# Windowed attention with two feed-forward layers: probabilities turned by a diagonal of reciprocal sums

**Profiler page.** The page is one execution under the profiler, slowest core; times in us unless marked ns, Lnnn a source line. Parts: engine busy times, 40 slices in busy tenths (PEclk is TensorE's granted clock), DMA queues, the critical chain, the costliest instruction groups (busy, mean ns, idle before and its releaser), DMA issues.

```text
span 548.2 us, 9478 instructions
## 1 busy us (share of the span) xinstructions
PE 519.6 (95%) x3109; PEld 437.4 (80%) x3109; DVE 430.3 (78%) x941; ACT 289.2 (53%) x645; POOL 101.9 (19%) x189
## 2 busy tenths in 40 slices
PE   3887999999999999999999999999999999999996
PEld 2666788888777788777899889888888988988895
DVE  5776988997889897778879758868976976976773
ACT  3686686688878778676576434324311522532210
POOL 6302012222302323144324040040040021000000
PEclk9988999999999999999999999999999999999999
DMA  7994144384434344001030201200020120100014
GB/s 183 251 242 117 40 127 133 83 250 129 124 113 136 101 133 142 2 0 40 1 117 0 74 6 39 78 1 14 26 77 0 39 77 0 38 0 1 1 57 173
DMA packets 25314, 43.34 MB, mean 79 GB/s; under 512 B 2876, under 2 KB 12104, under 8 KB 25272
## 3 DMA queue, kind: packets, MB, share of 16 engines
q1 hardware_dynamic: 24960, 42.81, 27.0%
q10 hardware_dynamic: 312, 0.01, 0.0%
HBM read 37.56 MB, written 5.24 MB: 78 GB/s over the span
## 4 chain that ended last, share of the span: by engine, by line
PE 71%; DVE 17%; ACT 5%; issue 4%; POOL 1%; DMA 1%; ACTq 0%; DVEq 0%; SPq 0%
PE hidden L503 8%; PE hidden L504 8%; PE hidden L505 8%; PE y_acc L503 3%; PE y_acc L505 3%; PE y_acc L504 3%; PE mixed L1684 3%; PE scores_a L503 3%; PE scores_a L504 3%; PE scores_a L505 3%; PE turned L1669 3%; DVE ln_lo L1317 2%; PE scores_b L503 2%; PE scores_b L505 2%; PE scores_b L504 2%
## 5 line engine op out<-in xcount | busy, mean ns | idle before, releaser
L919 ACT ACTIVATE pair_act_hi<-gate 128x512 fp32r<-128x512 f32 x20 | 12.7, 633 | 90.0 <-DVE gate L1431 90.0
L1446 DVE TENSOR_TENSOR out_acc<-hidden,out_acc 128x512 f32<-128x512 f32 x60 | 41.4, 690 | 14.2 <-PE hidden L505 12.8
L503 PE MATMUL hidden<-in_hi,xt_hi 128*128 128x512 f32 x96 | 42.5, 443 | 4.9 <-DVE xt_lo L1266 4.5
L791 ACT ACTIVATE probs<-logits,neg_max 128x232 f32<-128x232 f32 x96 | 45.8, 483 | 0.7 <-DVE neg_max L1239 0.6
L800 ACT ACTIVATE probs_t<-turned 116x512 f32<-116x512 f32 x44 | 26.3, 598 | 37.6 <-PE turned L1669 37.5
L503 PE MATMUL y_acc<-out_hi,ln_hi 128*128 128x512 f32 x96 | 39.8, 414 | 0.0
L781 ACT ACTIVATE qk_hi<-qk_raw 128x720 fp32r<-128x720 f32 (+1 forms) x48 | 34.7, 725 | 9.0 <-PE scores_b L1646 6.7
L505 PE MATMUL hidden<-in_hi,xt_lo 128*128 128x512 f32 x96 | 38.7, 403 | 0.0
L504 PE MATMUL hidden<-in_lo,xt_hi 128*128 128x512 f32 x96 | 38.6, 402 | 0.0
L505 PE MATMUL y_acc<-out_hi,ln_lo 128*128 128x512 f32 x96 | 37.7, 393 | 0.0
L504 PE MATMUL y_acc<-out_lo,ln_hi 128*128 128x512 f32 x96 | 37.6, 391 | 0.0
(11 more groups left out here) (263 smaller groups left out, 1689.6 us busy)
## 6 DMA issues: line engine op xcount, KB each, us to landing
qk_raw<-qk_pairs SPq DMA_DIRECT2D x72, 180.0 KB, 3.1
v_in<-v_windows SPq DMA_DIRECT2D x12, 448.0 KB
w_raw<-w_gate SPq DMA_DIRECT2D x6, 512.0 KB, 3.7
w_raw<-w_val SPq DMA_DIRECT2D x6, 512.0 KB, 4.7
down_raw<-w_down SPq DMA_DIRECT2D x6, 512.0 KB, 3.6
out<-out_acc SPq DMA_DIRECT2D x12, 256.0 KB, 2.0
qk_raw<-qk_pairs SPq DMA_DIRECT2D x24, 116.0 KB, 3.9
staging<-w_in SPq DMA_DIRECT2D x4, 512.0 KB, 5.8
```

Source lines behind the costliest of these rows:

```text
L503: pe.matmul(acc, hi, other_hi, start=first, stop=False)
L791: nc.scalar.activation(probs[:, p % 2, h], logits[:, 2 * (p % 2) + h], ACT.Exp, bias=neg_max[:, even, head:head + 1], scale=-1.0, accum_ou ...
L919: nc.scalar.activation(act_of(j, u, half)[0], gate[:, half], ACT.Copy).then_inc(act_rounded, 1)
L1446: nc.vector.tensor_tensor(out_acc[:, tt], o_ps[i % 2], out_acc[:, tt], ALU.add).then_inc(out_added, 1)
```

**Timings so far.**

| | before |
|---|---|
| time, median of 3 runs | 550.3 us (547.89 to 550.78) |
| profiled execution, own time | 550.02 us |
| span of the profiled execution | 548.2 us |
| PE busy | 519.6 us (95%), 3109 matmuls |
| weight loads (PEld) busy | 437.4 us (80%) |
| DVE busy | 430.3 us (78%), 941 instructions |
| ACT busy | 289.2 us (53%), 645 instructions |
| POOL busy | 101.9 us (19%), 189 instructions |
| mean granted clock | 0.991 |
| chain of waits, share of the span | PE 71%, DVE 17%, ACT 5%, issue 4%, POOL 1% |

**Reference program.**

```python
# 2 batches, 8 heads, 768 positions, head size 64
scores = q @ k.T / sqrt(D) - slopes * dist
scores = where(keep, scores, -1e9)
a = exp(scores - max(scores))
a = a / (sum(a) + 1e-09)
x = a @ v                                # 1536 tokens x 512
h = x @ w_in                             # 512 x 1024
solu = h * softmax(h)
y = (layer_norm(solu) * g_ln) @ w_out    # 1024 x 512
xn = y / rms(y) * rms_g
return (silu(xn @ w_gate) * (xn @ w_val)) @ w_down
```

**Modification.** The sums are inverted for each pair of heads instead of each tile. POOL multiplies the identity matrix by a head's reciprocal column, which gives a diagonal matrix for each head, and PE turns the probabilities by a matmul with that matrix where it used a transpose. What comes out is turned and divided, so the mixed values are only copied out of PSUM. The turning of the reciprocals on PE, its copy on ACT and the widening on DVE go. POOL's Newton steps are spread over the pairs' steps, two of the first bias tiles move from POOL to DVE, and the waits on `turned_x` follow the transposes that remain.

```diff
+            diag = sbuf(one, "diag", [P, 2, 2, P])
-            recip_wide = sbuf(one, "recip_wide", [P, heads, d])
 # POOL
+            def place_recip(n, p):
+                if n >= 2:
+                    pool.wait_ge(turned_ready, n - 1)
+                for h in range(2):
+                    head = 2 * p + h
+                    pool.tensor_scalar(diag[:, p % 2, h], ident[:], recip[:, head:head + 1], None, ALU.mult
+                                       ).then_inc(diag_ready, 1)
+            def invert_pair(n, even, p):
+                pool.wait_ge(denom_steps, 2 * n + 2)
+                place_recip(n, p)
...
-            for t in range(tiles):
-                newton(t)
-                for g in newton_y_after.get(t, ()):
-                    newton_y(g)
+            for t in range(last):
+                for p in range(pairs):
+                    if t == 0 and p == 0:
+                        invert_pair(pairs, 1, 0)
+                    n = pairs * (t + AHEAD) + p + 1
+                    if is_pair(n):
+                        invert_pair(n, n // pairs % 2, n % pairs)
+                    if p == 0 and t >= 1:
+                        newton(t - 1)
+                    if (t, p) in scale_at:
+                        newton_y(scale_at[t, p])
 # ACT
-            def copy_recip(a):
...
-                nc.scalar.activation(x[:], turned_x[:].rearrange("p (c n) -> p c n", c=pairs), ACT.Copy
-                                     ).then_inc(recip_copied, 1)
 # DVE
-            def invert_sums(a, even):
-                dve.wait_ge(probs_ready, heads * (a + 1))
-                nc.vector.tensor_scalar(denom[:], exp_sum[:, even], 1e-9, None, ALU.add).then_inc(denom_steps, 1)
-                dve.wait_ge(denom_steps, 3 * a + 1)
-                nc.vector.reciprocal(recip[:], denom[:]).then_inc(denom_steps, 1)
...
-                nc.vector.tensor_copy(recip_wide[:], recip[:].unsqueeze(2).to_broadcast([P, heads, d])
-                                      ).then_inc(denom_steps, 1)
+            def invert_sums(n, even, p):
+                here = slice(2 * p, 2 * p + 2)
+                dve.wait_ge(probs_ready, 2 * n + 2)
+                if n >= pairs:
+                    dve.wait_ge(diag_ready, 2 * (n - pairs) + 2)
+                nc.vector.tensor_scalar(denom[:, here], exp_sum[:, even, here], 1e-9, None, ALU.add
+                                        ).then_inc(denom_steps, 1)
+                dve.wait_ge(denom_steps, 2 * n + 1)
+                nc.vector.reciprocal(recip[:, here], denom[:, here]).then_inc(denom_steps, 1)
...
-                nc.vector.tensor_tensor(x[:], mixed[:].rearrange("p (c n) -> p c n", c=pairs), x[:],
-                                        ALU.mult).then_inc(x_ready, 1)
+                nc.vector.tensor_copy(x[:].rearrange("p c n -> p (c n)"), mixed[:]).then_inc(x_ready, 1)
 # DVE, at the end of a pair's step
+                    if (t, p) != (-1, 3):
+                        invert_sums(n + 1, 1 - even if p < pairs - 1 else even, (p + 1) % pairs)
 # PE
             def turn_pair(n, p):
...
-                pe.wait_ge(probs_ready, 2 * n + 2)
...
                 for h in range(2):
+                    pe.wait_ge(diag_ready, 2 * n + h + 1)
                     for half in range(2):
                         at = (2 * h + half) * P
-                        ins = pe.transpose(turned[0:HALF, at:at + P],
-                                           probs[:, p % 2, h, half * HALF:(half + 1) * HALF], ident[:])
+                        ins = pe.matmul(turned[0:HALF, at:at + P], probs[:, p % 2, h, half * HALF:(half + 1) * HALF],
+                                        diag[:, p % 2, h], start=True, stop=True)
...
-            def turn_recip(a):
...
-                for c in range(pairs):
-                    ins = pe.transpose(turned_x[:, c * P:(c + 1) * P],
-                                       recip_wide[:, 2 * c:2 * c + 2].rearrange("p h d -> p (h d)"), ident[:])
```

More of the change, by code:

```diff
@@ L267, in fused_kernel @@
         denom_steps = sem("denom_steps")
-        recip_turned = sem("recip_turned")
-        recip_copied = sem("recip_copied")
+        diag_ready = sem("diag_ready")
         x_ready = sem("x_ready")
@@ L452, in fused_kernel @@
         scale_at = {(4, 1): 0, (5, 2): 1, (8, 1): 2, (9, 2): 3, (10, 2): 4}
-        newton_y_after = {3: (0,), 4: (1,), 7: (2,), 8: (3,), 9: (4,), 10: (5,), 11: (6, 7)}
         groups_of_y = ((0, 2), (2, 4), (4, 6), (6, 8), (8, 9), (9, 10), (10, 11), (11, 12))
@@ L728, in newton_y @@
                         now += 2
+            def place_recip(n, p):
[8 more added lines that the diff above has]
+                place_recip(n, p)
             pool.wait_ge(dist_done, 1)
-            for h in range(2, heads):
+            for h in range(4, heads):
                 slope = 2.0 ** (-8.0 * (h + 1) / heads)
@@ L741, in _, with set_others @@
                           ).then_inc(gen_iota, 1)
-            pool.wait_ge(dist_done, 3)
[L744 to L747, removed]
+            def set_others(hs):
+                for h in hs:
+                    slope = 2.0 ** (-8.0 * (h + 1) / heads)
+                    pool.tensor_scalar(bias[:, 1, h, :], dist[:, 1], -slope / S_SCALE, None, ALU.mult
+                                       ).then_inc(bias_others, 1)
+            invert_pair(0, 0, 0)
+            invert_pair(1, 0, 1)
+            pool.wait_ge(dist_done, 3)
+            set_others((0, 1))
+            invert_pair(2, 0, 2)
+            set_others((2, 3))
+            invert_pair(3, 0, 3)
+            set_others(range(4, heads))
             def sum_w(j):
@@ L762, in sum_w @@
                 pool.tensor_tensor(added[:, 2], g2, added[:, 1], ALU.subtract).then_inc(w2_summed, 1)
-            for t in range(tiles):
-                newton(t)
-                for g in newton_y_after.get(t, ()):
-                    newton_y(g)
+            for t in range(last):
[9 more added lines that the diff above has]
+                        newton_y(scale_at[t, p])
+            newton(last - 1)
+            newton_y(5)
+            newton(last)
+            newton_y(6)
+            newton_y(7)
             sum_w(1)
@@ L800, in copy_turned @@
                 nc.scalar.activation(probs_t[:, p], turned[0:HALF, :], ACT.Copy).then_inc(probs_t_ready, 1)
-            def copy_recip(a):
-                act.wait_ge(recip_turned, a + 1)
-                if a >= 1:
-                    act.wait_ge(xt_split, a)
-                nc.scalar.activation(x[:], turned_x[:].rearrange("p (c n) -> p c n", c=pairs), ACT.Copy
-                                     ).then_inc(recip_copied, 1)
             def round_x(t, even):
@@ L972, in one_tile @@
                         round_block(act, 0, 1)
-                    if p == 3 and is_tile(a):
-                        copy_recip(a)
                     for c, half in round_1.get((t, p), ()):
@@ L1127, in local_distance, with set_bias @@
                     nc.vector.tensor_copy(dist[:, 1, 0:GLOBAL], key_dist[:]).then_inc(dist_done, 1)
-            def set_bias():
+            def set_bias(hs):
                 dve.wait_ge(dist_done, 1)
-                for h in range(2):
+                for h in hs:
                     slope = 2.0 ** (-8.0 * (h + 1) / heads)
@@ L1228, in take_logits @@
                 if n < pairs:
-                    dve.wait_ge(bias_first, 2)
-                    if p > 0:
-                        dve.wait_ge(bias_rest, 2 * p)
+                    dve.wait_ge(bias_first, 2 if p == 0 else 4)
+                    if p > 1:
+                        dve.wait_ge(bias_rest, 2 * (p - 1))
                 elif n < 2 * pairs:
@@ L1245, in copy_first_turned, with copy_x @@
                 nc.vector.tensor_copy(probs_t[:, p], turned[0:HALF, :]).then_inc(probs_t_ready, 1)
-            def invert_sums(a, even):
-                dve.wait_ge(probs_ready, heads * (a + 1))
-                nc.vector.tensor_scalar(denom[:], exp_sum[:, even], 1e-9, None, ALU.add).then_inc(denom_steps, 1)
-                dve.wait_ge(denom_steps, 3 * a + 1)
-                nc.vector.reciprocal(recip[:], denom[:]).then_inc(denom_steps, 1)
-                dve.wait_ge(denom_steps, 3 * a + 2)
-                if a >= 1:
-                    dve.wait_ge(recip_turned, a)
-                nc.vector.tensor_copy(recip_wide[:], recip[:].unsqueeze(2).to_broadcast([P, heads, d])
-                                      ).then_inc(denom_steps, 1)
-            def normalise_x(a):
-                dve.wait_ge(recip_copied, a + 1)
+            def invert_sums(n, even, p):
+                if not is_pair(n):
+                    return
+                here = slice(2 * p, 2 * p + 2)
[6 more added lines that the diff above has]
+                nc.vector.reciprocal(recip[:, here], denom[:, here]).then_inc(denom_steps, 1)
+            def copy_x(a):
                 dve.wait_ge(mixed_ready, pairs * (a + 1))
```

(34 more changed lines are left out.)

**Forecast.** TensorE was taken to set the pace, with DVE following closely. From 550.3 us, +17 net on TensorE, +6 for waits and -4 absorbed gave 569 us, range 555 to 584.

**After the run.** Change in run time: +5.8%.

The kernel became slower: 582.14 us (median of four, 581.57 to 584.05) against 550.54 us, a ratio of 1.058 (95% interval 1.055 to 1.060), or 31.6 us more.

The account below looks back on a forecast made before the run.

Parts of the forecast that it names:

- the waits: TensorE waiting where DVE runs late, as two DVE steps and two POOL instructions precede the turn: 6 us, about 4 us absorbed.
- The product: Turn of the probabilities on TensorE as true f32 matmuls: four products take about 0.9 us instead of 0.44, +22 us.
- 4 us of waits absorbed: About 4 us of the added time was to be absorbed by TensorE's 11 idle us.
- 0.24 us a product: Time of one unpaired true f32 product on TensorE, taken from the mixing with V at 0.12 us each, two heads sharing.
- The reciprocals' turn: Turning of the reciprocals on TensorE removed: 0.44 us per tile, 12 tiles, 5.3 us saved.
- DVE's net 8 us more of work: DVE loses 12 widenings (5.1 us) and gains 36 more additions and reciprocals (13 us), net +8 us.
- The strongest way to the other side: Unpaired f32 product lasts only 0.12 us, 5.3 us saved, waits hidden: about 546 us; chance of faster 0.08.

**Why the time rose, and why the prediction was only just wide enough.**

The direction was right and the range of 555 to 584 us held the 582.1 us, but by less than 2 us, and no term of the forecast gives the upper end: that it held is luck. Two terms of the sum were off in opposite directions, and the larger cause was forecast as the smaller.

*Main cause: the turn on TensorE now depends on matrices that POOL makes from reciprocals that DVE delivers late.* The prediction gave the waits 6 us. A kernel with the pair by pair inversions and the long products, in which POOL makes no matrices and the turn takes the identity, took 560.6 us; with the matrices made and read it is the changed kernel, 582.1 us. The difference, 21.5 us, is the cost of putting POOL between the exponentials and the turn; against the runs without matrices at the same clock (563.1 us at 0.991) it is 19.0 us. The profiled runs of the two, both at 0.991, say where it sits: the span grew by 18.8 us, of which 16.1 us is idle time of TensorE, which waited 16.4 us for matrices where it had waited 1.0 us for exponentials, and 6.6 us instead of 2.3 us for the gated tile that DVE normalises. The second wait comes from POOL's queue. With the matrices ahead of the Newton steps (POOL's small instructions for the layer norm), DVE's wait for Newton was 20.2 us, against 4.3 us in the kernel before; with Newton ahead, that wait went, TensorE's wait for the matrices grew from 13.1 to 20.5 us (from 20 to 330 us), and the kernel took 587.1 us. With Newton ahead and the matrices made but unread it took 555.8 us, no more than without matrices (557.6 and 558.2 us in the two runs with a like clock). So in that order the work on POOL costs nothing by itself: only the dependence on it does.

*The step that failed* was the size of the waits. The prediction added up the links of the chain, two DVE steps and two POOL instructions, at 1.5 us, which is about what they take (0.17 + 0.17 us on DVE, 1.18 us for two matrices), said that TensorE waits where DVE runs late, and gave that 6 us without working it out. The mechanism was right and its size was 19 to 21.5 us. DVE runs late nearly everywhere: POOL stood idle for its reciprocal before 46 of the 48 pairs. In 17 pairs DVE waited for the exponentials, and in the rest it reached the inversion after whatever stood ahead of it in its queue (0.9 us after the exponentials in the pair looked at). And a second path was left out altogether: what stands behind the matrices in POOL's queue, the Newton steps, becomes late with them, and DVE and TensorE with it. Of the 19 to 21.5 us this path took 8.4 to 10.9 us as measured with the matrices made but unread. DVE also waits for exponentials before the additions (8.0 us in all); as it did so for 12.2 us in the kernel without matrices, this is not shown to cost anything.

*The product* was forecast at 0.46 us more per pair, 22 us in all, with 4 us of waits absorbed. The size was right: 0.89 us against 0.44 us, and TensorE's busy time rose by 22.3 us when the matmul alone was put into the kernel before. That kernel took only 14.0 us more, and the change with transposes put back took 13.1 us less. So 5 us (in the profiled run) to 8 us (by the median) were absorbed, not 4; DVE's share of the chain fell from 17 to 12%.

The price of this term, 0.24 us a product, came from the mixing with V, on the assumption that two heads share the array; the price was close to the 0.22 us measured, and no run tests the assumption itself. The Trainium skill, "FP8 and Floating Point Precision", section TensorE Precision Notes, says that true FP32 takes four passes through the array. By that, as an estimate, 4 x 128 columns take as long as the 512 columns of one split product of a feed-forward layer, which is 0.23 us in this trace. The trace agrees with 0.89 / 4 = 0.22 us.

*The reciprocals' turn*, forecast at 5.3 us saved, and DVE's additional inversions, with the rest of the change, together took 3.7 us off (from 564.3 us with only the product changed to 560.6 us without matrices). The runs of the two overlap (561.8 to 567.1 and 557.6 to 563.1 us) and two of the latter had a higher clock, so this step is not clear of the noise. DVE's net 8 us more of work, which the prediction counted but put at no price of its own, did not show there.

*The strongest way to the other side* was that an unpaired product lasts as long as a transpose. It did not: 0.22 against 0.11 us.

From kernel to kernel the time went up by 14.0 us for the products, down by 3.7 us for the reciprocals and up by 21.5 us for the matrices. That these add up to the measured 31.6 us proves nothing, as each step starts where the last one ended.

**What to carry to other kernels.**

Moving a division ahead of a product that is on the path moves the division's whole chain onto the path. Price such a chain by where each engine's queue stands when its input arrives, not by the lengths of its instructions, and look at what else stands in the queue of the idle engine that gets the work: a short chain behind it may be one that somebody waits for. Here the work on POOL cost nothing when nobody had to wait for it and nothing urgent stood behind it. An instruction that replaces a transpose has to be priced in its own mode, for f32 here at twice the time.

**What the runs showed of the hardware.**

A record's length does not tell a true f32 matmul from a transpose: both show some 273 ns, but the matmul leaves two records per product and takes 0.22 us of TensorE against 0.11 us. The Trainium skill, "TensorE: Matmul & The Clock Gate", section Terms, gives the transpose mode as four times faster for FP32; as a turn of 128 x 116 it was twice as fast here, and the measurement decides.

POOL's multiplication of the 128x128 identity by a column took 603 ns as a rule and up to 2,006 ns, and 66.5 us of such work on POOL did not slow DVE or TensorE where nobody waited for it: with Newton first and the matrices unread the kernel took 555.8 us at a clock near full, and 557.6 and 558.2 us without matrices at such a clock.

The granted clock fell below full speed somewhere between 20 and 80 us in the profiled run of every kernel but one (means of 0.91 and 0.84 from 20 to 40 and 40 to 60 us before), and it differs between runs of one kernel: without the matrices two runs took 557.6 and 558.2 us at a mean clock of 0.999 and 0.997, and two 563.1 us at 0.991. A difference of 5 us between kernels of this kind can therefore be the clock's. The steps above of 10 us and more are the ones to build on; the 3.7 us of the reciprocals and the 5 us between the two orders on POOL are not.
